# Transposes four score tiles behind the scores in place of three, with six probability tiles, and the second copy of the rounded queries by DMA

### What is the reference?

```python
q_assign = np.argmax(np.einsum('bhsd,hcd->bhsc', q_n, c_n), axis=-1)   # 16 clusters
k_assign = np.argmax(np.einsum('bhsd,hcd->bhsc', k_n, c_n), axis=-1)
mask = q_assign[:, :, :, None] == k_assign[:, :, None, :]
scores = scale * np.matmul(q, k.transpose(0, 1, 3, 2))
scores = np.where(mask, scores, -1000000000.0)
scores = scores - np.max(scores, axis=-1, keepdims=True)
attn = np.exp(scores)
attn = attn / (np.sum(attn, axis=-1, keepdims=True) + 1e-09)
return np.matmul(attn, v).astype(np.float32)
```

### What does the change do?

The transposes of a tile, and the copies of them, come four iterations after its scores, not three, and the ring of probability tiles has six places. The two parts of the product with v move from the iterations 3 and 5 of each six to 4 and 0. `qB`'s first 64 rows are filled by a DMA from `qA` instead of by ScalarE. Two parts of the cluster choice of the next step (VectorE) now fall into iteration 3, and the last one into 6 instead of 7. The room for the two tiles comes from laying `w_outT_sb` over `w2_in`.

```diff
-LAG = 3
+LAG = 4
-RING = 4
+RING = 6
...
-CHOOSE_AT = [3, 4, 5, 6, 7]
+CHOOSE_AT = [3, 3, 4, 5, 6]
 ONEHOT_AT = 8
...
-COPY_Q_AT = [2, 4, 6, 8]
+COPY_Q_AT = [2, 4]
...
-        w_outT_sb = sb("w_outT_sb", [P, CT, DM])
...
+        w_outT_sb = w2_in[:, 0:CT, :]
...
-                    sp.wait_ge(qB_ready, 2 * (n - 1))
...
+            def move_q(n):
+                r = n % 2
+                sp.wait_ge(qA_ready, 2 * (n + 1))
+                sp.dma_start(qB[r][0:D, :, :].bitcast(F32), qA[r][0:D, :, :].bitcast(F32)).then_inc(qB_moved[r], 16)
...
+            move_q(0)
             for n in range(STEPS):
                 move_hot(n)
                 if n + 2 < STEPS:
                     load_qk(n + 2)
                 if n + 1 < STEPS:
                     load_v(n + 1)
+                    move_q(n + 1)
...
+            sp.wait_ge(out_gates_ready, 1)
             load_w2(0)
...
-            def copy_qB(n, a):
-                r = n % 2
-                act.activation(qB[r][0:D, a, :], qk[r][0:D, a, :], ACT.Copy).then_inc(qB_ready, 1)
...
-                if s >= TILES and s % 6 == 0:
+                if s >= 13 and s % 6 == 1:
                     copy_pv(s // 6 - 2)
...
-                    for s in (qA_ready, qB_ready, q_low, kA_ready, kB_ready):
+                    for s in (qA_ready, q_low, kA_ready, kB_ready):
                         pe.wait_ge(s, 2 * n + a + 1)
                     if a == 0:
+                        pe.wait_ge(qB_moved[r], 16 * (n // 2 + 1))
                         pe.wait_ge(hot_moved, 64 * (n + 1))
...
-            for s in range(NTILE + 6):
+            for s in range(NTILE + 7):
...
-                if s >= 9 and s % 6 in (3, 5):
-                    times_v(s // 6 - 1, (s % 6 - 3) // 2)
+                if s >= 10 and s % 2 == 0 and s % 6 != 2:
+                    times_v((s - 10) // 6, (s - 10) % 6 // 2)
...
-                if k >= 2:
-                    eng.wait_ge(prob_ready, 2 * k - 2)
+                if k >= RING // 2:
+                    eng.wait_ge(prob_ready, 2 * k - RING + 2)
```

More of the change, by code:

```diff
@@ L212, in build @@
         qA_ready = sem("qA_ready")
-        qB_ready = sem("qB_ready")
+        qB_moved = [sem(f"qB_moved{r}") for r in range(2)]
         q_low = sem("q_low")
@@ L580, in _ @@
                 copy_qA(0, a)
-            for a in range(2):
-                copy_qB(0, a)
             copy_hot(0)
@@ L597, in _ @@
                         copy_logits(n + 1)
-                    if i in COPY_Q_AT[:2]:
+                    if i in COPY_Q_AT:
                         copy_qA(n + 1, COPY_Q_AT.index(i))
-                    if i in COPY_Q_AT[2:]:
-                        copy_qB(n + 1, COPY_Q_AT.index(i) - 2)
                     if i == COPY_HOT_AT:
@@ L989, in _ @@
                     copy_probT(s - LAG)
-                if n + 1 < STEPS and i in CHOOSE_AT:
-                    choose(n + 1, CHOOSE_AT.index(i))
+                for part in range(5):
+                    if n + 1 < STEPS and i == CHOOSE_AT[part]:
+                        choose(n + 1, part)
             def conv(n):
```

### What did one profiled run look like?

One profiled execution on the slowest core, in us unless ns is written; L12 is line 12 of the kernel. 1 busy time (PEld: TensorE's weight loads), 2 busy tenths in 40 slices (PEclk: granted clock), 3 DMA queues, 4 the chain that ended last, 5 costly groups with the idle time before them and its releaser, 6 DMA issues.

```text
span 626.3 us, 9662 instructions
## 1 busy us (share of the span) xinstructions
PE 544.8 (87%) x3264; PEld 408.7 (65%) x3265; DVE 349.3 (56%) x591; ACT 287.0 (46%) x488; POOL 202.5 (32%) x209
## 2 busy tenths in 40 slices
PE   2779888797989797888999999199999999999995
PEld 1666556555555565555555444199999999989994
DVE  3185656666666756555699260044464754565641
ACT  3376656666666666655432411033343533344330
POOL 6476656665666565433000016001000010000010
PEclk9989999999999999999999999589999999999998
DMA  8404040302204010530491009601638245738451
GB/s 296 151 2 128 25 127 25 93 36 54 99 27 126 27 25 27 165 131 2 143 310 35 2 7 309 188 18 34 232 111 272 68 170 172 250 112 269 166 165 45
DMA packets 32121, 72.65 MB, mean 116 GB/s; under 512 B 4531, under 2 KB 6615, under 8 KB 32088
## 3 DMA queue, kind: packets, MB, share of 16 engines
q1 hardware_dynamic: 27256, 61.19, 30.6%
q0 software_dynamic: 2240, 6.31, 2.6%
q10 hardware_dynamic: 2592, 4.74, 2.3%
HBM read 57.23 MB, written 12.88 MB: 112 GB/s over the span
## 4 chain that ended last, share of the span: by engine, by line
PE 74%; POOL 9%; issue 8%; DMA 4%; DVE 3%; ACT 1%; SPq 1%; POOLq 0%; ACTq 0%
PE s L873 19%; PE pvm L755 11%; POOL prob L472 7%; PE s L792 7%; PE turn L740 7%; PE s L805 6%; PE turn L886 5%; PE turn L890 5%; PE turn L885 5%; PE s L731 4%; PE s L732 3%; POOL kB L441 2%; DMA gate_w<-in_gates 2%; PE pvm L863 1%; DMA scattered<-y_row,slot_i 1%
## 5 line engine op out<-in xcount | busy, mean ns | idle before, releaser
L960 DVE TENSOR_REDUCE neg_max<-s 128x1 f32<-128x768 f32 x96 | 91.4, 953 | 88.5 <-PE s L732 87.4
L472 POOL TENSOR_SCALAR prob<-prob,inverse 128x768 f32<-128x768 f32 x96 | 86.1, 908 | 114.0 <-DVE inverse L970 114.0
L873 PEld LDWEIGHTS s<-rowsT,w_sb 128*128 128x128 f32 x1024 | 119.2, 195 | 2.7 <-DVE rowsT L1099 1.4
L873 PE MATMUL s<-rowsT,w_sb 128*128 128x128 f32 x1024 | 119.5, 279 | 1.0 <-DVE rowsT L1099 1.0
L740 PE MATMUL turn<-ident,prob 128*128 128x128 f32 x576 | 82.0, 279 | 35.5 <-POOL prob L472 34.8
L740 PEld LDWEIGHTS turn<-ident,prob 128*128 128x128 f32 x576 | 65.7, 142 | 52.7 <-POOL prob L472 49.3
L568 ACT ACTIVATE prob<-s,neg_max 128x768 f32<-128x768 f32 x96 | 86.4, 900 | 21.0 <-DVE neg_max L960 21.0
L509 POOL DMA_INDIRECT out<-rows_out,tags x16 | 15.8, 985 | 213.3 <-DVE rows_out L1125 213.3
L658 ACT ACTIVATE hidden_hi<-s 128x512 fp32r<-128x512 f32 x32 | 19.1, 598 | 129.0 <-PE s L873 129.0
L731 PE MATMUL s<-kA,qA 128*128 128x384 f32 x192 | 75.5, 393 | 1.9 <-DMA kB<-hotT 1.9
L562 ACT ACTIVATE probT<-turn 128x384 f32<-128x384 f32 x96 | 47.1, 491 | 63.7 <-PE turn L740 63.0
(11 more groups left out here) (137 smaller groups left out, 634.4 us busy)
## 6 DMA issues: line engine op xcount, KB each, us to landing
w_in<-in_w SPq DMA_DIRECT2D x32, 512.0 KB, 4.9
w_sb<-in_w SPq DMA_DIRECT2D x32, 512.0 KB, 3.4
qk<-in_qkT SPq DMA_DIRECT2D x8, 768.0 KB, 4.5
kk<-in_kkT SPq DMA_DIRECT2D x8, 768.0 KB, 6.0
scattered<-blank SPq DMA_DIRECT2D x21, 257.0 KB, 7.2
rows_in<-scattered ACTq DMA_DIRECT2D x18, 257.0 KB, 3.7
v_tok<-in_v SPq DMA_DIRECT2D x8, 384.0 KB, 3.3
qB<-hotT SPq DMA_DIRECT2D x16, 96.0 KB, 2.1
```

Of the source, the lines that this page charges most:

```text
L472: pool.tensor_scalar(prob[m][:, :], prob[m][:, :], inverse[:, m:m + 1], 1.0, ALU.mult, ALU.mult).then_inc(prob_ready, 1)
L873: mm = pe.matmul(banks[f // 4][:, (f % 4) * P:(f % 4 + 1) * P], w1_sb[r][:, c, f * P:(f + 1) * P], rowsT[:, c, :], start=(c == 0), stop=(c ...
L960: eng.tensor_reduce(neg_max[:, m:m + 1], s_ring[j % 2][:, :, 0:HALF], AX.XY, ALU.max, negate=True).then_inc(max_ready, 1)
```

### How fast was the old version?

| what | before |
|---|---|
| median of 3 runs | 627.94 us (627.52 to 630.17) |
| the profiled execution | 628.02 us, span 626.3 us |
| TensorE busy over the span | 544.8 us (87%) |
| VectorE, ScalarE, GpSimd busy | 349.3, 287.0, 202.5 us |
| row maximum of a tile (VectorE, L960) | 953 ns |
| exponential of a tile (ScalarE, L568) | 900 ns, and 199 ns to read the row sum |
| multiplication by the inverse (GpSimd, L472) | 908 ns |
| copies of the transposes (ScalarE L562, VectorE L977) | 491 and 554 ns |
| second copy of the queries (ScalarE L549) | 14 of 832 ns between 30 and 300 us |
| TensorE busy, 188 to 228 us | 33.76 of 40 us, granted clock 1.00 |

### What happened to the run time?

Change in run time: -5.1%.

The changed kernel takes 596.16 us (median of 4 runs, 595.76 to 596.73) against 627.73 us (626.37 to 630.17) before: ratio 0.9494, 95% interval 0.9463 to 0.9524. The profiled execution has a span of 595.0 us, 31.3 us less than before. TensorE's first scores start at 24.29 us (24.55 before), and its first product with `w_val`, the end of the attention, at 271.63 us (302.89 before). So the attention takes 247.3 us in place of 278.3, and that is 31.0 of the 31.3 us.

The account below looks back on a forecast made before the run. TensorE was taken to bound the attention, but not alone, idle some 6 of each 40 us. Terms: 35 + 4 - 9 - 1 = 29 us, 628 to 599 us, 8 times in 10 between 589 and 611 us.

Parts of the forecast that it names:

- the end of TensorE's wait for GpSimd's multiplication: Attention, transposes of a pair's even tile: nearly all of 34.8 us in 40 waits of about 1 us should go.
- the step of the argument on what ends it: Attention: four iterations of distance give TensorE a further tile's work first, at least 1.40 us, above the longest wait's 1.4 us.
- that term: TensorE's wait for GpSimd in the attention: 35 us of gain in the sum, from 34.8 us of waits.
- The wait for the one-hot rows: TensorE's 6.1 us of waiting: perhaps 4 us go, as the choice ends one iteration earlier.
- What comes back: Between two products TensorE waits for VectorE's copy or the exponential two tiles back, some 0.3 us per tile; 9 us taken.
- The bound of 15 us: Most that waits between products could cost: some 0.3 us on four tiles of each six, at 16 groups.
- The query DMA: ScalarE's two copies per step are off the path and give nothing; the replacing DMA has several iterations to land.
- The rival: VectorE's and ScalarE's loop sets the time, GpSimd waits only change name: 636 us; slower by over 0.5% given 0.04.
- Its second half: Query DMA ahead of the one-hot DMAs in the same queue delays first scores of 7 steps by about 1 us each.
- The extra iteration at the end: One more iteration at the end of the loop costs about 1 us.

### Why was the prediction right?

**The time.** 599 us were forecast, between 589 and 611; 596.16 us were measured. The direction and the size are right. The main cause of the gain is the one that was named, the end of TensorE's wait for GpSimd's multiplication: 34.8 us in 40 waits before, none after, while the attention went from 278.3 to 247.3 us. But the step of the argument on what ends it was half right, and three of the terms were off, with errors that cancelled: some 48 us of waiting went and not 39, and some 17 us came back and not 10. That the total came within 3 us is in part luck.

**The cause of the gain: half right.** The prediction credited it to the distance of four tiles, since TensorE then has one more tile to do before it wants the multiplied one. It passed over the second part of the same edit, the products with v moved from odd into even iterations. With the products moved alone, distance still 3, the kernel took 601.4 us against 626.5. With the distance alone, products in odd iterations, it took 603.3 us. With both, and nothing else of the change, it took 599.2 us. With the distance taken out of the changed kernel it took 598.5 us, 2.3 more than with it. So both remove the same wait, and neither adds much to the other. VectorE inverts the sums of a pair of tiles only behind the maximum of the next even tile; from that tile's scores over its maximum, the inverse and GpSimd's multiplication to the transposes of the pair's first tile it is 3.4 us, TensorE had 2.2 us of work in between, and a product of 2.1 us or a tile of 1.4 us covers the 1.2 us that lack. Only in the pairs without a product does the distance do what the places can't: without it 11 waits, 8.0 us, were left.

**The size of that term: too small.** 35 us were set for it, the sum of the recorded waits. A pair with a recorded wait of 1.04 us became 1.23 us shorter (6.28 to 5.05 us), as a recorded wait leaves out the time by which instructions otherwise overlap. Scaled so, 34.8 us are worth 41. The five waits of a step in the middle of the attention bear it out: 4.1 us recorded, 5.0 us from start to start.

**The wait for the one-hot rows: more than was forecast, and mostly for another reason.** 4 of 6.1 us were to go because the choice of the clusters ends one iteration earlier; all 6.1 went. But with the products moved alone 1.1 us of this wait was left, and with products and distance 1.8 us, both with the choice where it was. The earlier choice is worth something else: two kernels that differ in it alone, both with four tiles of distance, the moved products and ScalarE's query copies, took 599.2 and 592.5 us. Of these 6.7 us some 4 lie in the steps (30.3 us became 29.7, in the iterations 8 to 10) and 2.6 in two longer steps that only the first of the two kernels has. What the iterations 8 to 10 had waited for was not traced to its end.

**What comes back: the wrong engine.** 9 us were set aside for VectorE's and ScalarE's loop between two products. (The bound of 15 us beside it doesn't fit its own factors: 0.3 us for 4 tiles in each of 16 groups is 19 us.) The transposes wait 2.5 us for their two copies (0.7 us before). The products let VectorE catch up: in the step from 82.47 us on it stands idle for 2.7, 0.2, 0.6 and 1.1 us ahead of the first maximum behind each of the four products, and for 58 us ahead of all maxima together. What does come back is a chain that the prediction's sum put at nothing: the one-hot rows of the next step, copied by ScalarE and moved by four DMAs in a row. Before, 7.3 us passed between that copy and the scores that need it, now 5.3, and each of the seven starts of steps waits, 11.6 us in all. With these rows made one tile earlier the kernel took 586.6 us, 9.5 less, and these waits were gone. The profile puts six of the seven down to GpSimd or ScalarE, which ended at nearly the same moment.

**The sum by the runs.** By the waits, each counted from start to start as it lengthens the iteration: 41 us for GpSimd and 7 for the one-hot transposes, less 13.4 at the seven starts of steps (11.6 recorded), less some 2 for the copies, less 1.4 for one step at a lower granted clock (31.13 us in place of 29.7) makes an estimate of 31 us; the attention became 31.0 us shorter. By the runs: the places of the products 25.1 us (626.5 to 601.4), the distance on top of them 2.2 (599.2), the earlier choice on top of both 6.7 (592.5), less some 3 for the query DMA, makes 31 of the 31.6 us that the change gave.

**The query DMA: no gain, as said, but a loss of some 3 us.** The prediction put ScalarE's two copies per step and the DMA that replaces them at nothing. With ScalarE's copies put back the kernel took 592.5 us. The steps of both kernels are equally long, 29.5 to 29.8 us, but for two in the changed kernel; there one-hot DMAs took 3.2 us to land in place of 2.2 and TensorE's clock fell afterwards. A kernel without the query DMA (distance and places changed, choice as before, 599.2 us) shows the same two steps. Why they come in some kernels and not in others was not settled.

**The rival** (636 us, the waits only changing their name) did not come: the waits that changed their name are the 11.6 and 2.5 us above, against some 41 removed. Its second half, first scores of seven steps later by about 1 us each, did come, but not by the query DMA: without it they still waited 1.3 to 1.4 us each. **The extra iteration at the end** was put at 1 us; from the last scores to the first product with `w_val` it is 13.3 us after and 13.1 before, so 0.2 us.

### What carries over to other kernels?

When an engine that runs its program in order waits for a chain on other engines, count the work that it has between the start of the chain and the wait, and look first for work of its own that can be put there: here moving 2.1 us of matmuls by one iteration, without any memory, gave 25.1 us, and a longer distance with two more buffers 23.2 us alone and 2.2 us on top. After such a gain everything that is placed by iteration has less time, so each side chain (here copy, four DMAs, landing: 5.3 us) has to be placed anew. Where a wait is put down to an engine whose result isn't needed there, as the program shows, another one, often a DMA, ended it at nearly the same time.

### What was not expected of the hardware?

**A VectorE operation on two columns took 1.00 us.** The changed kernel's timeline, VectorE and GpSimd:

```profile
167.98 1.81 POOL L457 TENSOR_TENSOR qA<-qk,qA 64x768 fp32r<-64x768 f32 x1
...
168.81 1.00 DVE L968 TENSOR_SCALAR inverse<-row_sum 128x2 f32<-128x2 f32 x1
```

It takes 0.16 us in most places, and here it ends at 169.81, with GpSimd's subtraction (169.79). In each step but one of the eight it takes about 1 us once. Over the 48 of them the mean rose from 159 to 291 ns, 6.3 us in all, and the product that picks the cluster rose from 448 to 820 ns. In the kernel before none of the 48 took over 170 ns, but there the last operation of the choice took 1660 ns on average, and 1024 after: it seems that which operations meet depends on the schedule. By the Trainium skill's page "SBUF — State Buffer", section "Who interferes with whom", VectorE's `tensor_scalar` in a two-port mode shares ports with GpSimd, and so do its operations with two inputs in SBUF when GpSimd reads SBUF; of two such operations the one that comes second is blocked until the first is done. The trace agrees: 1.00 us is the rest of GpSimd's 1.81. In which mode the operation ran, the trace doesn't say. TensorE's waits show little of it: none is for GpSimd's multiplication, and 1.2 us are for VectorE's copies.

**TensorE's clock fell after each of three waits of over 2 us.** In the changed kernel the granted clock was 1.00 in each stretch from 36 to 142 us, with waits of up to 1.64 us at the starts of steps, and 0.81 over the 9 us from 143 us on. That is a mean of its two levels (2.4 and 1.2 GHz): from 144 to 147 us it was 0.50. In it six transposes took 1.24 us in place of 0.82, and the step became 1.4 us longer. With the distance alone changed, TensorE waited 2.27 us ahead of 84.69 us and the clock was 0.81 from 85 to 94; with distance and places changed it waited 2.37 us ahead of 144.71, and the clock was 0.81 from 145 to 154. Each of the three waits had a DMA of the one-hot rows behind it that took 3.2 to 3.7 us to land, where most take 2.1 or 2.2. Why it was late is open. With the one-hot rows made a tile earlier three of their groups were late too (up to 2.6, 3.0 and 2.9 us), and no scores had to wait.

The clock was low elsewhere too, in parts of the first 11 us of the attention, in all eight kernels: matmuls of 384 columns took 0.52 us there in place of 0.34. In the kernel before, they had come to 0.34 us when TensorE waited 1.75 us ahead of 31.36 us; behind that wait they took 0.52 us again, and the granted clock was 0.59 from 32 to 36. In the changed kernel the profile gives 1.00 for these first 11 us, though the matmuls from 31.94 to 33.68 took the same 0.52 us: the figure for the granted clock can miss a stretch, and the durations show it.
